# Second expert stage: the next rows turned behind the send-back, the next expert's weights asked for by GpSimd

### Which function is being tuned?

```python
def _moe2_ref(x, expert_emb, tau, w1, w2) -> np.ndarray:
    N, D = x.shape              # 22912, 128
    E = expert_emb.shape[0]     # 8
    ...
    expert_idx = np.argmax(logits, axis=1)
    ...
    for e in range(E):
        mask = expert_idx == e
        h = np.maximum(x[mask] @ w1[e], 0.0)            # 128 -> 1024
        out[mask] = gate_w[mask, None] * (h @ w2[e])    # 1024 -> 128
```

### Which lines change?

The second stage's weights are asked for by GpSimd, in an `enter` of its own ahead of each section, on two new semaphores `w_next`; SyncE keeps the first expert's load. In every tile but the first, `turn(g + 2)` stands right behind `send_back(g)`, ahead of the fourth `up`, instead of ahead of the eighth.

```diff
+    w_next = [sem(f"w{m + 1}_next") for m in range(2)]
...
             load_x(more, sp.snap(sp.to_reg(more * T + row), min_val=0, max_val=HEIGHT - T))
-            e = sp.value_load(plan[0:1, EXPERTS + s + 1:EXPERTS + s + 2], min_val=0, max_val=NE - 1)
-            sp.wait_ge(w_ready, start * 2 + 2)
-            load_weights(e)
...
             else:
                 send_back(g)
+                turn(g + 2)
             pe.wait_ge(w_ready, start * 2 + 2)
             for c in range(3, HC):
-                if c == HC - 1:
+                if opens and c == HC - 1:
                     turn(g + 2)
                 up(g, q, c)
                 down(g, q, c - 3)
...
             if part == 0:
-                act.wait_ge(w_in[m], s * 16 + 32)
+                act.wait_ge(w_next[m], s * 16 + 16)
...
+        def enter(s, q, start, end):
+
+            e = pool.value_load(plan[0:1, EXPERTS + s + 1:EXPERTS + s + 2], min_val=0, max_val=NE - 1)
+            pool.wait_ge(w_ready, start * 2 + 2)
+            pool.dma_start(w_raw[:, 0, :], io["moe2_w1"][bass.ds(e, 1)].rearrange("e d f -> d (e f)")
+                           ).then_inc(w_next[0], 16)
+            pool.dma_start(w_raw[:, 1, :], io["moe2_w2"][bass.ds(e, 1)].rearrange("e p f -> p (e f)")
+                           ).then_inc(w_next[1], 16)
+
         ends = limits(pool, plan)
-        sections(pool, ends, None, body)
+        sections(pool, ends, enter, body)
```

### What did one profiled run look like?

How to read it: one execution, slowest core, us unless ns; L and a number is a source line. 1 busy time by engine, 2 the same in 40 slices (tenths; PEclk the granted TensorE clock), 3 DMA queues, 4 the chain that set the end, 5 groups by cost and what they waited for, 6 DMA issues and landing times.

```text
span 1843.8 us, 37551 instructions
## 1 busy us (share of the span) xinstructions
PE 1779.1 (96%) x10514; PEld 1424.2 (77%) x10514; DVE 1442.0 (78%) x3289; ACT 1174.1 (64%) x2461; POOL 918.5 (50%) x885
## 2 busy tenths in 40 slices
PE   8999999999988699999999999997999999999998
PEld 5777777777757578888888888876888888888886
DVE  6558999999987967777777777776777777777776
ACT  2885555555535467777777777774666666666665
POOL 2446555555542067777777777773333333333333
PEclk9999999999989799999999999998999999999999
DMA  2003456556848421111111111225211121121221
GB/s 96 1 10 103 111 127 130 126 130 148 201 96 180 69 82 49 47 46 49 47 46 49 47 46 49 45 60 111 69 46 44 44 64 45 56 76 43 86 67 59
DMA packets 233471, 138.30 MB, mean 75 GB/s; under 512 B 142185, under 2 KB 221171, under 8 KB 233251
## 3 DMA queue, kind: packets, MB, share of 16 engines
q1 hardware_dynamic: 211490, 97.46, 22.7%
q0 software_dynamic: 21888, 39.70, 7.5%
HBM read 96.13 MB, written 43.09 MB: 76 GB/s over the span
## 4 chain that ended last, share of the span: by engine, by line
PE 89%; DVE 4%; issue 2%; POOL 1%; DMA 1%; SPq 1%; ACT 1%; POOLq 0%; ACTq 0%; DVEq 0%
PE ps L1586 18%; PE ps L1590 18%; PE ps L1587 18%; PE ps L419 8%; PE ps L432 7%; PE ps L458 5%; PE ps L444 5%; PE ps L1760 2%; PE ps L2294 1%; PE ps L2272 1%; PE ps L1737 1%; PE ps L1211 1%; PE ps L1197 1%; PE ps L392 1%; SPq L328 1%
## 5 line engine op out<-in xcount | busy, mean ns | idle before, releaser
L2508 POOL DMA_INDIRECT out<-moe_o,moe_idx x192 | 187.8, 978 | 382.5 <-DVE moe_o L2433 328.7
L2423 DVE SCALAR_TENSOR_TENSOR moe_h_lo<-ps,moe_h_hi 128x512 fp32r<-128x512 f32 x384 | 259.9, 689 | 119.1 <-ACT moe_h_hi L2357 111.7
L1586 PE MATMUL ps<-moe_x_hi,moe_w_hi 128*128 128x512 f32 x760 | 306.5, 403 | 3.9 <-DVE moe_w_lo L2396 1.9
L1586 PE MATMUL ps<-moe_h_hi,moe_w_hi 128*128 128x512 f32 x760 | 305.0, 401 | 0.0
L2357 ACT ACTIVATE moe_h_hi<-ps 128x512 fp32r<-128x512 f32 x384 | 230.2, 599 | 108.2 <-PE ps L1590 100.0
L1590 PE MATMUL ps<-moe_h_lo,moe_w_hi 128*128 128x512 f32 x760 | 297.7, 392 | 0.5 <-DVE moe_h_lo L1964 0.4
L1590 PE MATMUL ps<-moe_x_lo,moe_w_hi 128*128 128x512 f32 x760 | 298.1, 392 | 0.0
L1587 PE MATMUL ps<-moe_x_hi,moe_w_lo 128*128 128x512 f32 x760 | 296.9, 391 | 0.0
L1587 PE MATMUL ps<-moe_h_hi,moe_w_lo 128*128 128x512 f32 x760 | 296.5, 390 | 0.0
L1964 DVE SCALAR_TENSOR_TENSOR moe_h_lo<-ps,moe_h_hi 128x512 fp32r<-128x512 f32 x376 | 256.8, 689 | 34.3 <-ACT moe_h_hi L1848 28.2
L1848 ACT ACTIVATE moe_h_hi<-ps 128x512 fp32r<-128x512 f32 x376 | 225.4, 604 | 82.5 <-PE ps L1590 67.9
(11 more groups left out here) (252 smaller groups left out, 3160.8 us busy)
## 6 DMA issues: line engine op xcount, KB each, us to landing
moe_x<-rows SPq DMA_DIRECT2D x49, 260.0 KB
X<-in_x SPq DMA_DIRECT2D x64, 192.5 KB, 5.3
V<-in_v SPq DMA_DIRECT2D x64, 192.5 KB, 4.2
XF<-in_xf SPq DMA_DIRECT2D x64, 192.5 KB, 2.6
moe_w_raw<-in_moe_w SPq DMA_DIRECT2D x24, 512.0 KB, 4.3
SPEC<-attention SPq DMA_DIRECT2D x23, 512.0 KB, 7.8
attention<-POOLED SPq DMA_DIRECT2D x48, 220.0 KB
rows<-moe_out,moe_r_idx POOLq DMA_INDIRECT x196
```

Source lines behind the costliest of these rows:

```text
L1586: nc.tensor.matmul(o, hi, m_hi, start=start, stop=False)
L2423: nc.vector.scalar_tensor_tensor(out=h_lo[c][:], in0=ph[c % 4][:], scalar=0.0, in1=h_hi[c][:].bitcast(F32), op0=ALU.max, op1=ALU.subtract) ...
L2508: pool.indirect_dma_start(dst, bass.IndirectOffsetOnAxis(ap=idx[:, a:a + 1].bitcast(U32), axis=0), o[:, a, :], None, bounds_check=last_row ...
```

### How long did it take before?

| | before |
|---|---|
| time, median of 3 | 1849.58 us (1848.95 to 1850.51) |
| profiled execution | 1845.63 us, span 1843.8 us |
| busy, share of the span | PE 96%, DVE 78%, ACT 64%, POOL 50% |
| chain that ended last | PE 89%, DVE 4%, issue 2%, POOL, DMA, SPq and ACT 1% each |
| output scatters, four to a tile (L2508) | 192 |

### What did the forecast say?

The prediction took TensorE to bound the kernel where the change acts. About 0.45 us net in each of some 46 tiles (21 us) and 3 us for the weights led to 1872 us, 8 times in 10 between 1852 and 1892 us.

### Did it help?

The edit cost 2.8% of the run time.

The changed kernel takes 1899.85 us (median of 4, 1896.61 to 1903.19) against 1849.26 us (4 runs): a ratio of 1.0277, 95% interval 1.0264 to 1.0290, so 50.6 us slower. The profiled execution took 1900.89 us, its span is 1899.2 us.

A forecast was written before the change was run, and what follows sets the result against it.

The forecast's parts named there:

- The rows arrive 2.28 to 2.58 us after they are asked for, a wait of 0.4 to 0.7 us.: At the early turn: rows wanted at 1410.81 us come at 1411.2 to 1411.5 us, so TensorE waits 0.4 to 0.7 us.
- It repeats in each tile, as the next load is asked for at the end of the tile held up.: Over some 46 tiles: the wait of 0.4 to 0.7 us doesn't even out later and is added whole.
- Two blocks of transposes together save 0.1 us.: Behind the send-back: one change between transposes and products less in each tile, gaining about 0.1 us.
- The net of a tile: In each of some 46 tiles: the wait for rows less the transposes' gain, about 0.45 us, 21 us in all.
- Weights asked for by GpSimd cost 3 us, as they run beside the rows.: At seven expert changes: weights no longer queue behind the rows, which may come about 0.5 us later, 3 us in all.

### Why was the prediction right in kind and wrong in size?

The prediction said slower, because the early turn would find the rows not there in each tile; that is what happened. The cause of the 50.6 us: TensorE waits about 1.0 us a tile for rows that SyncE can ask for only at the end of the tile before. With the same early turn and the buffer freed some 7 us earlier, the wait is gone and the kernel takes 1853.18 us (1849.3 before); with the turn 1.4 us later (and in the opening tiles where it was), 1849.11 us. The forecast was 1872 us, 22 us slower, with an upper bound of 1892 us. What failed is the sum: it had 21 of the 44.6 us of the later tiles, nothing of the opening tile's 6.8, and 3 us for the weights that the runs don't show (21 and 3 make 24, not 22, but that is small beside it).

- *The rows arrive 2.28 to 2.58 us after they are asked for, a wait of 0.4 to 0.7 us.* This is the term that failed. In the tile shown the transposes begin 2.88 us after the rows are asked for, and the median to landing is 2.8 us. The prediction let the signal come with the last data. In the trace after, the last data move 2.56 us after the issue (1445.30 us), and the transposes start 0.32 us later, at 1445.62 us; nothing was put down for that time. They could have started 0.44 us after the send-back (1444.14), as in the kernel with the buffer freed early, so the wait is 1.04 us. The Trainium skill, "DMA: Bandwidth & Descriptors", section "Anatomy of one DMA", says of GpSimd's transfers that the semaphore can't be raised until the last byte is confirmed at its target, and puts most of some 2 us there; for this load by SyncE the trace has about 0.3 us between the last data and the start, so the direction agrees and the size doesn't.
- *It repeats in each tile, as the next load is asked for at the end of the tile held up.* Right, and the chain shows it as a circle: load 2.9, TensorE 6.8, ScalarE and VectorE 3.2 us.
- *Two blocks of transposes together save 0.1 us.* Right in sign; 0.06 us (11.79 against 11.85 us a tile, without waits). The 0.23 us between products that it was worked out from is in the trace, but not in the rows named for it. The net of a tile was put at 0.45 us and is 0.97: 44.6 us for 46 tiles instead of 21.
- *The opening tile was left out.* The rows there took 6.3 us to land, TensorE waited 3.7 us, and the granted clock then stood at 0.50 for about 5 us of its work: 6.8 us. That the padding writes (260 KB each, into the unused ends of the experts' regions), which SyncE issues just before, slow this load is argued from the busy transfer engines (share 1.23 from the issue at 1280.90 until 1282.95 us, 0.79 in the wait), not shown. It isn't the weights: with the turn early and SyncE asking for the weights only at 1303.60 us, this tile still took 19.52 us. The two sizes, 44.6 and 6.8 us, add up to 51.4; measured are 50.6.
- *Weights asked for by GpSimd cost 3 us, as they run beside the rows.* Wrong in sign, under the early turn. The prediction had the weights behind the rows in SyncE's order; but in the kernel before, at a change of the expert, the weights were asked for at 1479.67 and 1480.12 us and the next rows behind them, at 1481.16. With the weights left to SyncE and the turn early the kernel takes 1932.45 us: at each change the rows are asked for about 1.1 us later than in other tiles, behind 1 MB of weights, TensorE waits 3.1 to 3.8 us and the clock halves. So GpSimd's asking saves 33 us of what the turn would have cost. With the turn late it is worth nothing (1849.34 us). It isn't GpSimd that saves them but the order: with SyncE asking for the rows ahead of the weights the kernel takes 1899.10 us. The same page of the Trainium skill, section "Issuing engines are not separate DMA queues", says that asking from several engines saves only the issuing engine's time; in the sense that the transfers need no second engine this run agrees, but the place in one engine's order was worth 33 us here.

### What carries over to other kernels?

Before a use of a singly buffered tile is moved forward, find the event that frees the buffer, and add the whole time from issue to the first use, signal included; if that passes the new place, the delay closes a circle and is paid in every tile. The slack of the late place is not waste: here the turn was moved by 24 products (some 5.5 us), and the last 1.4 us of them decided between nothing and about 1 us in each tile. If the early place is wanted, free the buffer earlier first, and let the small load that is waited for go ahead of the big one that isn't.

### What did the runs show of the hardware?

- A wait can cost more than its length. Waits of about 1 us in every 12.8 us left the granted clock at 1.00. With waits of 3.3 and 3.7 us it fell to 0.50 and stood there for 5.6 and 5.2 us of the work behind, and such tiles took 4.7 to 6.8 us more than in the kernel before. At 2.2 us it went either way: a wait of 2.15 us (second opening tile's turn put back) was followed by 0.50 for 3.3 us, and one of 2.21 us (rows asked for ahead of the weights, opening tile) left the clock at 1.00.
- The load of 260 KB shows no traffic for the first microsecond after its issue (asked for at 1408.92, the transfer engines' share is 0.00 until 1409.50 and 0.04 until 1410.00 us in the kernel before), moves its data in the next 1.4 us or so, and is usable some 2.8 us after the issue, 0.3 us behind the last data (kernel after).
